# Seven products instead of eight for the first stage's output weights

## The diff under test

Stage 1 takes its chunks in pairs as well, in tiles 1 to 11, with seven products of 256 columns for `w_out`. The 384-wide tile comes first in stage 1 and keeps the eight products. Both stages now use a form with four sums of weight blocks (S1 to S4) and four planes of sums of hidden blocks (T1 to T4), of which T2 is made from T1 and T4 from T2. In stage 1 ScalarE squares a pair's even chunk and VectorE its odd one; ScalarE rounds three raw planes (768 columns) and four planes of sums (1024 columns); VectorE takes a pair's low half of the sums behind the next pair's squares. The pairs run two ahead. The seven planes fill `y_psum`, so stage 1 has no second half of it; the sum of squares of the tile before goes to `bank0`. ScalarE copies the planes out (`m_out1`) and GpSimd combines them. The four weight sums of stage 1 are made by GpSimd at the start. `x_raw` has one buffer in the place of two, and `w_out2` lies where the first stage's weights lay, so it is loaded and split after stage 1.

```diff
+LAG_PAIRS = 2
+PAIRS1, PAIRS2 = F1 // 2, F2 // 2
+B11, B12, B21, B22 = 0, 1, 2, 4
+T1, T3, T2, T4 = range(4)
+RAW, SPLIT = 3, 7
+S1, S2, S3, S4 = range(4)
+A11, A12, A22, A21 = range(4)
+X, P1, P2, P3, P4, P5, P6, P7 = range(8)
...
+            def combine(n):
+                m = m_copy
+                pool.tensor_tensor(m[:, P6, :], m[:, P6, :], m[:, P1, :], ALU.add).then_inc(m_folded, 1)
+                pool.wait_ge(m_folded, 2 * n - 1)
+                pool.tensor_tensor(m[:, X:P7 + 1:P7 - X, :], m[:, P5:P7 + 1:P7 - P5, :],
+                                   m[:, P6:P6 + 1, :].to_broadcast([P, 2, HALF_TILE]), ALU.add).then_inc(m_folded, 1)
+                pool.wait_ge(m_folded, 2 * n)
+                pool.tensor_tensor(y_quarters[:, 1:3, :], m[:, X:P7 + 1:P7 - X, :], m[:, P3:P4 + 1, :],
+                                   ALU.add).then_inc(y_combined, 1)
+                pool.tensor_tensor(y_quarters[:, 0:4:3, :], m[:, P1:P7 + 1:P7 - P1, :], m[:, P2:P5 + 1:P5 - P2, :],
+                                   ALU.add).then_inc(y_combined, 1)
+            def combine1(t):
+                pool.wait_ge(y_copied, t + 1)
+                pool.wait_ge(x_stored, 16 * t)
+                combine(t)
...
+            def even_relu(t, p):
+                s = F1 * t + 2 * p
                 act.wait_ge(pre_ready, s + 1)
-                if not known(s, 2):
-                    act.wait_ge(hidden_done, s - 1)
-                act.activation(act_out[:, f % 2, 0:w], bank[f % BANKS][:, 0:w], ACT.Relu).then_inc(act_done, 1)
...
+                    act.wait_ge(even_squared, pair1(t, p))
+                act.activation(act_out[:, 0, :], bank[2 * p % BANKS][:, :], ACT.Relu).then_inc(act_done, 1)
+            def even_square(t, p):
+                s = F1 * t + 2 * p
                 act.wait_ge(act_done, s + 1)
-                if not known(s, SLOTS):
-                    act.wait_ge(hidden_used, s - SLOTS + 1)
-                act.activation(hidden_hi[:, f % SLOTS, 0:w], act_out[:, f % 2, 0:w], ACT.Square).then_inc(hidden_hi_done, 1)
+                if not (known(t, 2) and p == 0):
+                    act.wait_ge(raw_lo_done, pair1(t, p))
+                act.activation(right_raw[:, B11:B12 + 1, :], halves(act_out[:, 0, :]), ACT.Square).then_inc(even_squared, 1)
+            def odd_relu(t, p):
+                s = F1 * t + 2 * p
+                act.wait_ge(pre_ready, s + 2)
...
+                    act.wait_ge(odd_squared, pair1(t, p))
+                act.activation(act_out[:, 1, :], bank[(2 * p + 1) % BANKS][:, :], ACT.Relu).then_inc(act_done, 1)
+            def raw_high(s, slot):
+                act.wait_ge(hidden_used, s - 3)
+                act.activation(right_hi[:, slot, 0:RAW, :], right_raw[:, B11:B22 + 1:B21 - B11, :], ACT.Copy).then_inc(raw_hi_done, 1)
+            def sums_high(s, n, slot):
+                act.wait_ge(hidden_used, s - 2)
+                act.wait_ge(right_summed, 3 * (n + 1))
+                act.activation(right_hi[:, slot, RAW:, :], right_sum[:, slot, :, :], ACT.Copy).then_inc(hidden_hi_done, 2)
...
+            def m_out1(t):
                 act.wait_ge(hidden_used, F1 * (t + 1))
-                if not known(t, 1):
-                    act.wait_ge(x_stored, 16 * t)
-                act.activation(y[:, :, 0:w], y_psum[:, buf, :, 0:w], ACT.Copy).then_inc(y_copied, 1)
+                act.wait_ge(x_normalised, DC * t)
+                act.activation(m_copy[:, P1:, :], m_psum[:, 0:7, :], ACT.Copy).then_inc(y_copied, 1)
...
+            def tile1(t, buf, last=False):
+                for p in range(PAIRS1):
+                    s, n, slot = F1 * t + 2 * p, pair1(t, p), p % 2
+                    after = (t, p + 1) if p + 1 < PAIRS1 else (t + 1, 0)
+                    if p == 4:
+                        ss_high(t - 1)
+                    act.wait_ge(odd_squared, n + 1)
+                    act.wait_ge(even_squared, n + 1)
+                    raw_high(s, slot)
+                    if p == 1 and known(t, 2):
+                        y_out1()
+                    elif p == 1:
+                        m_out1(t - 1)
+                    ends = last and p == PAIRS1 - 1
+                    if not ends:
+                        next_pair(*after)
+                    if p == 4:
+                        root(t - 1, bank[0])
+                    if not ends:
+                        even_square(*after)
+                    sums_high(s, n, slot)
+                    if p == 2:
+                        y_square(t - 1)
+                    if p == 3:
+                        x_high(TILE, t + 1, 1 - buf)
...
+            def first_sums(n, slot):
+                raw, total = right_raw, right_sum[:, slot, :, :]
+                dve.tensor_tensor(total[:, T1:T3 + 1, :], raw[:, B12:B22 + 1:B22 - B12, :], raw[:, B11:B12 + 1, :],
+                                  ALU.subtract).then_inc(right_summed, 1)
+            def second_sum(n, slot):
+                dve.wait_ge(right_summed, 3 * n + 1)
+                dve.tensor_tensor(right_sum[:, slot, T2, :], right_raw[:, B22, :], right_sum[:, slot, T1, :],
+                                  ALU.subtract).then_inc(right_summed, 1)
+            def third_sum(n, slot):
+                dve.wait_ge(right_summed, 3 * n + 2)
+                dve.tensor_tensor(right_sum[:, slot, T4, :], right_raw[:, B21, :], right_sum[:, slot, T2, :],
+                                  ALU.subtract).then_inc(right_summed, 1)
+            def raw_low(n, slot):
+                dve.wait_ge(raw_hi_done, n + 1)
+                dve.tensor_tensor(right_lo[:, slot, 0:RAW, :], right_raw[:, B11:B22 + 1:B21 - B11, :],
+                                  f32(right_hi[:, slot, 0:RAW, :]), ALU.subtract).then_inc(raw_lo_done, 1)
+            def sums_low(s, slot):
+                dve.wait_ge(hidden_hi_done, s + 2)
+                dve.tensor_tensor(right_lo[:, slot, RAW:, :], right_sum[:, slot, :, :],
+                                  f32(right_hi[:, slot, RAW:, :]), ALU.subtract).then_inc(hidden_lo_done, 2)
...
             def tile1(t):
+                for p in range(PAIRS1):
+                    s, n = F1 * t + 2 * p, pair1(t, p)
+                    slot = p % 2
+                    dve.wait_ge(act_done, s + 2)
+                    if not (known(t, 2) and p == 0):
+                        dve.wait_ge(right_summed, 3 * n)
+                        dve.wait_ge(raw_lo_done, n)
+                    dve.scalar_tensor_tensor(out=right_raw[:, B21:B22 + 1:B22 - B21, :], in0=halves(bank[(2 * p + 1) % BANKS][:, :]),
+                                             scalar=0.0, in1=halves(act_out[:, 1, :]),
+                                             op0=ALU.max, op1=ALU.mult).then_inc(odd_squared, 1)
+                    dve.wait_ge(odd_squared, n + 1)
+                    dve.wait_ge(even_squared, n + 1)
+                    first_sums(n, slot)
+                    if not (known(t, 2) and p == 0):
+                        sums_low(s - 2, 1 - slot)
+                    second_sum(n, slot)
+                    raw_low(n, slot)
+                    third_sum(n, slot)
...
+                if known(s, F1 + BANKS):
+                    if s >= BANKS:
+                        pe.wait_ge(hidden_lo_done, s - BANKS + 1)
+                elif f % 2 == 0:
+                    pe.wait_ge(act_done, s - BANKS + 1)
+                else:
+                    pe.wait_ge(odd_squared, pair1(t, f // 2 - 1))
+                if f == 12 and not known(t, 1):
+                    pe.wait_ge(rms_ready, 2 * t)
...
+            def seven_products(a11, a12, a22, sums, s, n, p, pairs):
+                slot = p % 2
+                b11, b21, b22, t1, t3, t2, t4 = [[a[:, slot, m, :] for a in (right_hi, right_lo)] for m in range(SPLIT)]
+                def add(m, left, right, opens=False):
+                    out, start, stop = m_psum[:, m - P1, :], p == 0 and opens, p == pairs - 1
+                    pe.matmul(out, left[0], right[0], start=start, stop=False, skip_group_check=True)
+                    pe.matmul(out, left[0], right[1], start=False, stop=False, skip_group_check=True)
+                    return pe.matmul(out, left[1], right[0], start=False, stop=stop, skip_group_check=True)
+                pe.wait_ge(raw_lo_done, n + 1)
+                add(P1, a11, b11, opens=True)
+                add(P2, a12, b21)
+                add(P3, sums[S4], b22, opens=True).then_inc(hidden_used, 1)
+                pe.wait_ge(hidden_lo_done, s + 2)
+                add(P5, sums[S1], t1, opens=True)
+                add(P7, sums[S3], t3, opens=True)
+                add(P6, sums[S2], t2)
+                add(P4, a22, t4).then_inc(hidden_used, 1)
+            def products1(t, p):
+                if p == 0:
+                    pe.wait_ge(y_copied, t)
+                if p == 0 and known(t, 2):
+                    pe.wait_ge(left1_lo_done, 4)
+                quadrants = [[wo1_hi[:, q, p, :], wo1_lo[:, (q + 1) % 4, p, :]] for q in (A11, A12, A22)]
```

(221 more changed lines are left out.)

493 lines of the change are left out of this document (196 added, 297 removed).

## What the kernel has to compute

```python
def reference(q, k, v, tau, w_in, w_out, w_gate, w_val, w_out2, rms_g):   # 6016 tokens, width 256
    x = attention_over_channels(q, k, v, tau)     # (6016, 256)
    h = np.maximum(x @ w_in, 0.0)                 # 2048 wide
    x = h * h @ w_out
    xn = x / np.sqrt(np.mean(x * x, axis=-1, keepdims=True) + 1e-06) * rms_g
    g, val = xn @ w_gate, xn @ w_val              # 1536 wide
    return silu(g) * val @ w_out2
```

## Where the time went without the edit

| | |
|---|---|
| median of three runs | 1145.38 us |
| the profiled execution's own time | 1145.22 us |
| span of its trace | 1143.4 us |
| PE busy | 1138.0 us (100%), 5706 matmuls |
| DVE / ACT / POOL busy | 716.9 us (63%) / 587.9 us (51%) / 300.2 us (26%) |
| chain that ended last | PE 99% |
| granted TensorE clock | 1.00 |

### Its profile

The page is one execution under the profiler, slowest core; times in us unless marked ns, Lnnn a source line. Parts: engine busy times, 40 slices in busy tenths (PEclk is TensorE's granted clock), DMA queues, the critical chain, the costliest instruction groups (busy, mean ns, idle before and its releaser), DMA issues.

```text
span 1143.4 us, 15653 instructions
## 1 busy us (share of the span) xinstructions
PE 1138.0 (100%) x5706; PEld 980.6 (86%) x5706; DVE 716.9 (63%) x959; ACT 587.9 (51%) x858; POOL 300.2 (26%) x239
## 2 busy tenths in 40 slices
PE   9999999999999999999999999999999999999999
PEld 8788888888888888888988888888888888888898
DVE  6875666656556555556655766767666676766663
ACT  6765565555565654655644444434444444444443
POOL 0000563553342243243332121112211112111120
PEclk9999999999999999999999999999999999999999
DMA  9610022021011011011020201101011010100000
GB/s 365 253 59 1 1 79 79 1 79 38 1 37 38 1 37 37 0 33 36 3 92 1 69 1 37 38 1 37 0 37 37 0 37 0 37 32 0 19 1 33
DMA packets 21265, 48.10 MB, mean 42 GB/s; under 512 B 1888, under 2 KB 3936, under 8 KB 20832
## 3 DMA queue, kind: packets, MB, share of 16 engines
q1 hardware_dynamic: 20640, 46.93, 11.5%
q10 hardware_dynamic: 576, 0.52, 0.1%
HBM read 35.13 MB, written 12.32 MB: 41 GB/s over the span
## 4 chain that ended last, share of the span: by engine, by line
PE 99%; DVE 0%; ACT 0%; issue 0%; POOL 0%; ACTq 0%; POOLq 0%
PE bank L875 19%; PE bank L876 19%; PE bank L877 19%; PE y_psum L877 8%; PE y_psum L876 8%; PE y_psum L875 8%; PE y_psum L1033 4%; PE y_psum L1032 4%; PE y_psum L1031 4%; PE bank L882 3%; PE bank L887 0%; PE y_psum L1001 0%; DVE q_rnorm L711 0%; ACT y L602 0%; ACT expd L483 0%
## 5 line engine op out<-in xcount | busy, mean ns | idle before, releaser
L744 DVE SCALAR_TENSOR_TENSOR bank<-bank,act_out 128x512 f32<-128x512 f32 (+1 forms) x192 | 131.3, 684 | 198.5 <-ACT act_out L509 198.5
L509 ACT ACTIVATE act_out<-bank 128x512 f32<-128x512 f32 (+1 forms) x192 | 112.7, 587 | 172.0 <-PE bank L877 167.2
L875 PE MATMUL y_psum<-hidden_hi,wo_hi 128*128 128x512 f32 (+1 forms) x432 | 165.1, 382 | 0.0
L877 PE MATMUL y_psum<-hidden_hi,wo_lo 128*128 128x512 f32 (+1 forms) x432 | 165.1, 382 | 0.0
L876 PE MATMUL y_psum<-hidden_lo,wo_hi 128*128 128x512 f32 (+1 forms) x432 | 165.0, 382 | 0.0
L829 DVE TENSOR_TENSOR right_raw<-bank,act_out 128x512 f32<-128x512 f32 x120 | 82.8, 691 | 105.9 <-PE bank L877 92.7
L876 PE MATMUL bank<-x_lo,w_hi 128*128 128x512 f32 (+1 forms) x384 | 147.6, 385 | 0.0
L877 PE MATMUL bank<-x_hi,w_lo 128*128 128x512 f32 (+1 forms) x384 | 147.6, 384 | 0.0
L875 PE MATMUL bank<-x_hi,w_hi 128*128 128x512 f32 (+1 forms) x384 | 147.6, 384 | 0.0
L360 POOL TENSOR_TENSOR x_lo<-x_raw,x_hi 128x512 fp32r<-128x512 f32 (+1 forms) x48 | 65.7, 1388 | 300.8 <-ACT x_hi L479 300.8
L748 DVE TENSOR_TENSOR hidden_lo<-bank,hidden_hi 128x512 fp32r<-128x512 f32 (+1 forms) x192 | 130.6, 680 | 7.9 <-DVE bank L744 0.4
(11 more groups left out here) (136 smaller groups left out, 2193.0 us busy)
## 6 DMA issues: line engine op xcount, KB each, us to landing
x_raw<-vT SPq DMA_DIRECT2D x11, 512.0 KB, 4.3
normalised_x<-y SPq DMA_DIRECT2D x11, 512.0 KB, 3.0
x_raw<-normalised_x SPq DMA_DIRECT2D x11, 512.0 KB, 4.1
outT<-y SPq DMA_DIRECT2D x11, 512.0 KB, 3.0
qk_raw<-q SPq DMA_DIRECT2D x9, 512.0 KB, 8.7
qk_raw<-k SPq DMA_DIRECT2D x9, 512.0 KB, 10.0
win_raw<-w_in SPq DMA_DIRECT2D x4, 512.0 KB, 11.0
qk_raw<-w_out SPq DMA_DIRECT2D x2, 1024.0 KB, 12.4
```

What stands on the lines that cost most here:

```text
L509: act.activation(act_out[:, f % 2, 0:w], bank[f % BANKS][:, 0:w], ACT.Relu).then_inc(act_done, 1)
L744: dve.scalar_tensor_tensor(out=pre, in0=pre, scalar=0.0, in1=act_out[:, f % 2, 0:w], op0=ALU.max, op1=ALU.mult).then_inc(hidden_done, 1)
L875: pe.matmul(out, left[0], right[0], start=start, stop=False)
L877: return pe.matmul(out, left[1], right[0], start=False, stop=stop)
```

## Forecast, written ahead of the run

TensorE was taken as the bound: 18 us saved in stage 1, less 9 us of gaps (6 in tiles, 3 between stages), gives 9 us; 1136 us predicted, range 1127 to 1152 us, faster by over 0.2% with 0.75.

## On the chip

New time over old: 1.0957, so slower.

The changed kernel takes 1254.53 us (median of four runs, 1252.54 to 1258.0) against 1145.47 us before: a ratio of 1.0957, with a 95% interval from 1.0932 to 1.0981. It is 109 us slower, where 9 us faster had been forecast.

The account below looks back on a forecast made before the run.

Parts of the forecast that it names:

- A pair's product falls from 2.72 to 2.51 us: Stage 1, TensorE: 21 matmuls of 256 columns replace 12 of 512 per pair for w_out, saving 18 us over 88 pairs.
- 0.5 us of gap per tile: Stage 1, TensorE: a gap expected from one set of PSUM sums and the square sum's wait, 6 us in all.
- VectorE needs about 4.4 us a pair: Stage 1: VectorE's work per pair, by the slope between 512 and 1280 columns, fits within TensorE's 5.24 us.
- The strongest way to the other side: Stage 1: the ScalarE and VectorE loop takes 5.6 us a pair, loses 14 us, 1159 us; slower overall had 0.17.
- ScalarE's forecast of 4.5 us a pair: Stage 1: ScalarE needs 3.7 us a pair, 4.5 us with the per-tile copy, rounding and normalisation, within TensorE's 5.24 us.
- 3 us once between the stages: Between stages 1 and 2: a single 3 us TensorE gap, as w_out2 is split late and the copy precedes the first product.

## Review

### Why the prediction was wrong

The kernel came out 109 us slower and not 9 us faster, and the main cause is that VectorE and GpSimd hold each other up. In stage 1 the change gives VectorE five instructions a pair that read two SBUF tiles, and GpSimd runs for 24.5 of the 51 us of a tile (402 to 453 us) beside them. Reading one of the two inputs from PSUM instead, with GpSimd's work left in place, brought the kernel from 1254.5 to 1152.2 us; cutting most of GpSimd's instructions to 32 columns in nine of the eleven tiles, with VectorE's left as they were, brought it to 1179.2 us, and the last six whole tiles of that kernel to 42.8 us each, where the changed kernel needs 52.2 us on average. The Trainium skill, "SBUF — State Buffer", says in its section "Who interferes with whom" that a VectorE instruction with two SBUF inputs contends with a GpSimd instruction that reads SBUF, and in "Summary: rules for kernel authors" that the second of them to issue is blocked until the first finishes. The traces agree that such instructions wait: 1024 columns took 1.22 us while GpSimd idled and 2.31 us beside it, and the mean fell from 1.55 to 1.22 us with one SBUF input.

Point by point:

- *A pair's product falls from 2.72 to 2.51 us, so 18 us are to be had.* Right: 21 passes took 2.52 us in stage 1. The gain exists: with one of VectorE's inputs in PSUM a tile takes 42.84 us (ten distances between square sums, from 125.1 to 553.5 us) against 43.75 us before (304.55 to 348.30 us). Over eleven tiles that is 10 us, near the 12 us that 18 us less 0.5 us of gap per tile had promised.
- *VectorE needs about 4.4 us a pair, so it fits into 5.24 us.* This is the step that failed. 4.4 us is right for a VectorE that is alone: the six instructions of a pair (the square, the sum of 512 columns, the low half of 1024, a sum of 256, the low half of 768, a sum of 256) take 0.68 + 0.69 + 1.22 + 0.42 + 0.95 + 0.42 = 4.4 us when one input comes from PSUM. In the changed kernel they average 0.68 + 0.81 + 1.55 + 0.79 + 1.29 + 0.93 = 6.05 us. The five stretched ones add 1.7 us a pair, 13.4 us a tile. With the two reciprocals of a tile (1.74 us each, 0.44 us a pair), which the sum left out, that is the 6.5 us that a pair took: VectorE set the pace. The sum had no term for GpSimd, because its rows came from instructions that ran undisturbed. In stage 1 before, GpSimd was busy as well (192.6 of the 485 us from 125 to 610 us), but VectorE's low half read one operand from a bank in PSUM and kept its 691 ns; the row of 1280 columns had both operands in SBUF, but lay in stage 2, where GpSimd was busy for 84 of 500 us (640 to 1140 us).
- *The strongest way to the other side: the loop of ScalarE and VectorE takes 5.6 us a pair, 1159 us.* The place was right and the reason was not. A pair took 52.23 / 8 = 6.5 us (ten distances between 126.6 and 648.9 us), while the loop without GpSimd's interference keeps up with TensorE: the tile is then 42.84 us, 5.36 us a pair with the square sum in it. ScalarE's forecast of 4.5 us a pair held in both (33.5 us a tile, 4.2 us a pair).
- *0.5 us of gap per tile at the square sum* (the matmul that sums the squares for the normalisation). With one input in PSUM the wait there is 0.23 us. In the changed kernel it is 3.3 us on average (36.3 us over eleven), and behind one of 3.5 us the 256-column passes started 0.213 us apart rather than 0.120 (446.22 to 450.70 us), at a granted clock of 0.50, which is 1.2 GHz for 2.4. Moving this matmul one pair later took the wait away, and the kernel still took 1252.9 us: TensorE then waited for VectorE's low halves instead.
- *3 us once between the stages.* Too little: it is a wait of 6.8 us, and 2.1 us more at the lower clock. Two stalls, this one and one at the start, remain when one input comes from PSUM and the kernel takes 1152.2 us, 16 us above the forecast of 1136 us.

The one between the stages, in the changed kernel's PE timeline, with the pieces of the chain that lead to it (start, us, what):

```profile
739.92 0.58 PE L1195 MATMUL y_psum<-right_hi,wo_hi 128*128 128x256 f32 x1 [6.07 <-ACT y L718]
```

```profile
731.85 3.31 POOL y L428 x2
735.18 3.58 DMA normalised_x<-y
738.84 1.03 ACT y L718
```

The first product of stage 2's pairs waits for the copy into `y`, that one for the store of stage 1's last tile, and that one for GpSimd's normalisation. The last tile had 384 columns before and has 512 now, and GpSimd has to combine its planes first. With one input in PSUM the wait is 6.8 us, and the 21 passes behind it then take 4.65 us (640.24 to 644.89 us) in place of 2.51, at a granted clock of 0.50. The other stall is at the start, again through VectorE and GpSimd:

```profile
58.15 2.23 DVE L853 TENSOR_TENSOR wo_lo<-qk_raw,wo_hi 128x512 fp32r<-128x512 f32 x1
...
66.57 0.68 DVE L853 TENSOR_TENSOR wo_lo<-qk_raw,wo_hi 128x512 fp32r<-128x512 f32 x1
...
56.98 2.85 POOL L446 TENSOR_TENSOR left_sum<-qk_raw 128x1024 f32<-128x1024 f32 x1
...
62.71 2.73 POOL L450 TENSOR_TENSOR left_sum<-qk_raw,left_sum 128x1024 f32<-128x1024 f32 x1
```

GpSimd forms the four sums of weights (until 65.4 us) while VectorE splits the output weights: 512 columns take 2.23 us beside it and 0.68 us after it. TensorE waits 1.2 us and 4.1 us there, with both inputs in SBUF and with one in PSUM alike, and had neither wait in the kernel before. Together these are 1.2 + 4.1 + 6.8 + 2.1 = 14.2 us, and three waits of 1.1, 0.9 and 0.5 us stand beside them. The 1145.5 us before, less the 10 us gained in the tiles, plus these 16.7 us come to the 1152.2 us, within what such a sum can tell. No run took the stalls away: that they make up the rest is read from the traces, not shown by an experiment.

The hint stood in the trace before. In stage 2 the same sum of two SBUF tiles takes 0.69 us while GpSimd idles and 1.78 us while GpSimd combines planes, 1.09 us more (VectorE, then GpSimd):

```profile
820.21 0.69 DVE L834 TENSOR_TENSOR right_raw<-right_raw 128x512 f32<-128x512 f32 x1
...
828.70 1.78 DVE L834 TENSOR_TENSOR right_raw<-right_raw 128x512 f32<-128x512 f32 x1
...
828.31 1.63 POOL L440 TENSOR_TENSOR y<-m_copy 128x512 f32<-128x512 f32 x1
```

Idle time hid it there, since a pair of stage 2 takes TensorE about 24 x 0.227 + 2.51 = 8.0 us.

### What to carry to other kernels

Cost a VectorE instruction with two SBUF inputs by what GpSimd does in the same stretch: add up to one GpSimd instruction to each (here about 1.1 us beside 512 columns), however few columns it has, and check the sum against the time that the pace-setting engine leaves. Many short two-input instructions are the worst form for this: on average 256 columns grew from 0.42 to 0.79 and 0.93 us, and 1024 columns from 1.22 to 1.55 us. With one operand read from PSUM the wait was gone here. A busy share of an engine off the critical path is no headroom as long as its durations come from a stretch in which its neighbour was idle or its operands lay elsewhere.

### What the runs showed of the hardware that had not been expected

- The price of the interference does not go by VectorE's own columns: beside GpSimd instructions of 512 columns, 1024 columns went from 1.22 to 2.31 us and 256 columns from 0.42 to 1.51 us, 1.09 us each. Beside longer GpSimd instructions it was higher: next to sums of 1024 columns, 512 columns of VectorE went from 0.68 to 2.23 us, 1.55 us more.
- The odd chunk's square, with one operand in PSUM and one in SBUF, did not stretch beside GpSimd (677 ns on average in the changed kernel, 676 ns where the other five instructions read one input from PSUM).
- Moving the square sum raised the granted clock between 400 and 600 us from 0.94 to 0.97, and the kernel was only 1.7 us shorter by the medians (1254.5 and 1252.9 us): TensorE did not set the pace there.
